# Complex-decay attention and two MLPs in one kernel: weight-fold products, step tables and output stores placed anew

## What was changed

- The 64 fold products are spread otherwise: 40 in unit -2 (before: 42), and 9, 5, 3, 4, 3 in slots 0, 1, 3, 5, 7 of unit -1 (before: 7, 7, 4, 4 in slots 0 to 3). The rows' copies and stores move with them.
- Behind chunk 0, `scatter_last(0)` (the rows of chunk 2) is issued ahead of the stores of x. All six stores of chunk 0 and three of chunk 2's six are issued by ScalarE. As `store_x` stands in ScalarE's program for each chunk, ScalarE waits there for `y_low` each time.
- `CHAIN` becomes two tables, one for ScalarE and one for VectorE, which SyncE follows as well.
- The weight pieces come in another order, and their loads and splits stand in other slots. Piece 4 is loaded behind chunk 2, not behind chunk 1.
- In unit 0, S of the second chunk moves from slot 8 to 9. In the later units the stages move from TK 1, 5, 9, S 2, 6, 10, YU 4, 8, 12 to TK 1, 5, 8, S 2, 6, 10, YU 3, 7, 11.

```diff
--- before.py
+++ after.py
@@ -289,31 +289,34 @@
         units = range(-2, NU)
         PADS = 12
 
-        ORDER_W = (0, 1, 4, 2, 5, 6, 3, 7)
-        HIGH_W = dict(zip(((-1, 7), (-1, 8), (-1, 9), (0, 0), (0, 1), (0, 2), (0, 4), (0, 8)), ORDER_W))
-        LOW_W = dict(zip(((-1, 7), (-1, 8), (-1, 9), (0, 2), (0, 3), (0, 4), (0, 5), (0, 9)), ORDER_W))
+        ORDER_W = (0, 1, 4, 3, 5, 2, 6, 7)
+        HIGH_W = dict(zip(((-1, 5), (-1, 7), (-1, 11), (-1, 14), (0, 1), (0, 2), (0, 4), (0, 8)), ORDER_W))
+        LOW_W = dict(zip(((-1, 8), (-1, 11), (-1, 12), (0, 2), (0, 3), (0, 4), (0, 5), (0, 9)), ORDER_W))
 
         def w_ready(i):
 
             return ORDER_W.index(i) + 1
 
-        CHAIN = {-1: (None, 0, 0, 0, 1, 2, 3, 4, 5, 6, 8, 9, 16, 17),
-                 0: (3, 4, 5, 6, 7, 8, 9, 10, 11, 12, 13, 14, 15, 15),
-                 1: (0, 1, 2, 3, 4, 5, 6, 7, 8, 9, 10, 11, 12, 13)}
-
-        def steps(u, sl):
+        CHAIN_ACT = {-1: (None, 0, 0, 0, 1, None, 3, None, None, 8, 9, 9, None, None),
+                     0: (4, 4, 5, 5, 7, None, 9, None, None, 13, 14, 15, None, None),
+                     1: (0, None, 2, 3, 4, None, 6, None, None, 8, 10, 13, None, None)}
+        CHAIN_DVE = {-1: (None, 0, None, 0, 1, 3, 4, 5, 6, 8, 8, 9, 16, 17),
+                     0: (None, 5, None, 7, 8, 9, 10, 11, 13, 13, 14, 15, 15, 15),
+                     1: (None, 1, None, 3, 4, 5, 6, 7, 8, 10, 11, 11, 13, 15)}
+
+        def steps(u, sl, chain):
 
             if u == -2:
                 return [(0, sl)] + [(1, 0)] * (sl == FT1 - 1)
             if u + 2 >= NU:
                 return []
-            late = [(u + 1, t) for t, at_ in enumerate(CHAIN.get(u - 1, ())) if at_ == FT1 + sl]
-            return late + [(u + 2, t) for t, at_ in enumerate(CHAIN[min(u, 1)]) if at_ == sl]
+            late = [(u + 1, t) for t, at_ in enumerate(chain[min(u - 1, 1)]) if at_ == FT1 + sl] if u >= 0 else []
+            return late + [(u + 2, t) for t, at_ in enumerate(chain[min(u, 1)]) if at_ == sl]
 
         W4 = x2_sb
 
-        W3_MM = {-2: {5: 40, 12: 2}, -1: {0: 7, 1: 7, 2: 4, 3: 4}}
-        W3_COPY = {(-2, 12): (0, 1, 2, 3, 4), (-1, 1): (5,), (-1, 2): (6,), (-1, 3): (7,)}
+        W3_MM = {-2: {5: 40}, -1: {0: 9, 1: 5, 3: 3, 5: 4, 7: 3}}
+        W3_COPY = {(-2, 14): (0, 1, 2, 3, 4), (-1, 2): (5,), (-1, 3): (6,), (-1, 7): (7,)}
         assert sum(sum(n.values()) for n in W3_MM.values()) == FT2 * FT2
         w3_banks = acc + hb
 
@@ -321,13 +324,13 @@
                     + [(i, j) for i in range(len(w3_banks), FT2) for j in range(FT2)])
 
 
-        STAGE = {-1: ((0, 3, 6), (1, 4, 7), (2, 5, 8)), 0: ((3, 7, 11), (4, 8, 12), (6, 10, 13))}
+        STAGE = {-1: ((0, 3, 6), (1, 4, 7), (2, 5, 8)), 0: ((3, 7, 11), (4, 9, 12), (6, 10, 13))}
 
         def chunk(u, sl, stage):
 
             if not -1 <= u < NU - 1:
                 return None
-            at_ = STAGE.get(u, ((1, 5, 9), (2, 6, 10), (4, 8, 12)))[("TK", "S", "YU").index(stage)]
+            at_ = STAGE.get(u, ((1, 5, 8), (2, 6, 10), (3, 7, 11)))[("TK", "S", "YU").index(stage)]
             return CPU * (u + 1) + at_.index(sl) if sl in at_ else None
 
         def scattered(f, b, r):
@@ -374,6 +377,23 @@
         def mlp_n(u, sl):
 
             return FT1 * u + sl if u >= 0 else None
+
+        X_ON_ACT = {0: (0, 6), 2: (3, 6)}
+
+        def store_x(eng, g, first, end):
+
+            u, j = divmod(g, CPU)
+            eng.wait_ge(s["y_low"], g + 1)
+            y = yHL[:, :].bitcast(F32).rearrange("p (b n) -> p b n", n=P)
+            x = xv(u).bitcast(F32)[:, :, j * P:(j + 1) * P]
+            moves = ((x[0:D, 0:6, :], y[0:D, 0:6, :]),
+                     (x[D:D2, 0:6, :], y[YM:YM + D, 0:6, :]),
+                     (x[D2:P, 0:2, :], y[0:P - D2, 6:8, :]),
+                     (x[D2:P, 2:4, :], y[YM:YM + P - D2, 6:8, :]),
+                     (x[D2:D2 + 16, 4:6, :], y[P - D2:D, 6:8, :]),
+                     (x[D2 + 16:P, 4:6, :], y[YM + P - D2:YM + D, 6:8, :]))
+            for dst, src in moves[first:end]:
+                eng.dma_start(dst, src).then_inc(s[f"x_dma{u % 2}"], 16)
 
         def store_x2(sp, u):
             sp.wait_ge(s["mlp1_out_act"], 2 * (u + 1))
@@ -702,23 +722,6 @@
                 sp.dma_start(w3o_dram[i * P:(i + 1) * P, :], w3_row[:, (i % W3_SLOTS) * DM:(i % W3_SLOTS + 1) * DM]
                              ).then_inc(s[f"w3_row_stored{i % W3_SLOTS}"], 16)
 
-            def store_x(g):
-
-                u, j = divmod(g, CPU)
-                if g == CPU:
-                    for i in range(W3_SLOTS):
-                        sp.wait_ge(s[f"w3_row_stored{i}"], 16 * len(range(i, FT2, W3_SLOTS)))
-                sp.wait_ge(s["y_low"], g + 1)
-                y = yHL[:, :].bitcast(F32).rearrange("p (b n) -> p b n", n=P)
-                x = xv(u).bitcast(F32)[:, :, j * P:(j + 1) * P]
-                done = s[f"x_dma{u % 2}"]
-                sp.dma_start(x[0:D, 0:6, :], y[0:D, 0:6, :]).then_inc(done, 16)
-                sp.dma_start(x[D:D2, 0:6, :], y[YM:YM + D, 0:6, :]).then_inc(done, 16)
-                sp.dma_start(x[D2:P, 0:2, :], y[0:P - D2, 6:8, :]).then_inc(done, 16)
-                sp.dma_start(x[D2:P, 2:4, :], y[YM:YM + P - D2, 6:8, :]).then_inc(done, 16)
-                sp.dma_start(x[D2:D2 + 16, 4:6, :], y[P - D2:D, 6:8, :]).then_inc(done, 16)
-                sp.dma_start(x[D2 + 16:P, 4:6, :], y[YM + P - D2:YM + D, 6:8, :]).then_inc(done, 16)
-
             load_a(0)
             sp.dma_start(cst[:, 0:2 * P + 3], consts).then_inc(s["constants_dma"], 16)
             for j in range(FT2):
@@ -733,37 +736,39 @@
                 load_w(i)
             for u in units:
                 for sl in range(FT1):
-                    if (u, sl) == (-1, 5):
-                        for i in range(len(w3_banks), FT2):
-                            store_w3(i)
                     if (g := chunk(u, sl, "YU")) is not None:
-                        store_x(g)
-                        if g % CPU == 0:
+                        if g == 0:
+                            scatter_last(0)
+                            for i in range(len(w3_banks)):
+                                store_w3(i)
+                        if g == CPU:
+                            for i in range(W3_SLOTS):
+                                sp.wait_ge(s[f"w3_row_stored{i}"], 16 * len(range(i, FT2, W3_SLOTS)))
+                        store_x(sp, g, 0, X_ON_ACT.get(g, (6, 6))[0])
+                        if g > 0 and g % CPU == 0:
                             scatter_last(g // CPU)
                         if g + 2 < NC:
                             load_v(g + 2)
-                        if g == 1:
-                            load_w(4)
+                        if g == 0:
+                            load_w(2)
+                            load_w(3)
                         if g == 2:
-                            for i in range(5, PIECES):
+                            for i in range(len(w3_banks), FT2):
+                                store_w3(i)
+                            for i in range(4, PIECES):
                                 load_w(i)
                     if (g := chunk(u, sl, "TK")) is not None and g + CPU < NC:
                         if g % CPU == 1:
                             load_pair(g // CPU + 1)
                         if g % CPU == 2:
                             load_last(g // CPU + 1)
-                    for p, t in steps(u, sl):
+                    for p, t in steps(u, sl, CHAIN_DVE):
                         if t == 11 and p + 1 < NU:
                             load_a(p + 1)
                         if t == 13:
                             for c in range(2):
                                 for i in range(2):
                                     scatter_pair(sp, p, c, i)
-                            if p == 0:
-                                for i in range(len(w3_banks)):
-                                    store_w3(i)
-                                for i in (2, 3):
-                                    load_w(i)
                     if sl == 2 and u >= 1:
                         store_x2(sp, u - 1)
                     if u == NU - 1 and sl == 8:
@@ -1060,7 +1065,7 @@
                         high_g(n)
                         if sl == 1 and u > 0:
                             evac_x2_act(act, u - 1)
-                        for p, t in steps(u, sl):
+                        for p, t in steps(u, sl, CHAIN_ACT):
                             pre(p, t)
                     if (g := chunk(u, sl, "TK")) is not None and not last_of_batch(g):
                         act.wait_ge(s["kT_psum"], 2 * carried(g) + 1)
@@ -1076,8 +1081,9 @@
                             act.wait_ge(s["y_low"], g)
                             act.wait_ge(s[f"x_dma{(g - 1) // CPU % 2}"], x_landed(g - 1))
                         act.copy(yv(0), bP[:, :].rearrange("p (i n) -> p i n", n=P)).then_inc(s["y_high"], 1)
```

(3 more changed lines are left out.)

## What the kernel has to compute

```python
# attention: batch 4, heads 8, sequence 768, head width 48
for t in range(S):
    S_re, S_im = ar*S_re - ai*S_im + outer(k[t], v[t]), ar*S_im + ai*S_re   # a = (ar, ai), magnitude capped at 0.999
    y[t] = q[t] @ S_re
x = y as (3072 tokens, 384)
# first MLP: w_in 384x2048, w_out 2048x384
h = x @ w_in
x = (h * clip(h + 3, 0, 6) / 6) @ w_out
# second MLP: w1, w2 384x1024, w3 1024x1024, w_out 1024x384
out = (((x @ w1) * (x @ w2)) @ w3) @ w_out
```

## The kernel as it stood

| what | value |
|---|---|
| time, median of 3 runs (lowest, highest) | 930.41 us (930.38, 932.6) |
| the profiled execution: time, span | 932.32 us, 930.5 us |
| PE busy | 880.1 us (95%) |
| PEld busy | 809.7 us (87%) |
| DVE busy | 496.5 us (53%) |
| ACT busy | 431.7 us (46%) |
| POOL busy | 71.6 us (8%) |
| granted TensorE clock, mean | 0.984 |

### Its profile

The page is one execution under the profiler, slowest core; times in us unless marked ns, Lnnn a source line. Parts: engine busy times, 40 slices in busy tenths (PEclk is TensorE's granted clock), DMA queues, the critical chain, the costliest instruction groups (busy, mean ns, idle before and its releaser), DMA issues.

```text
span 930.5 us, 14826 instructions
## 1 busy us (share of the span) xinstructions
PE 880.1 (95%) x5721; PEld 809.7 (87%) x5721; DVE 496.5 (53%) x797; ACT 431.7 (46%) x653; POOL 71.6 (8%) x64
## 2 busy tenths in 40 slices
PE   6976988899999999999999999999999999999996
PEld 3656988899998989998989999998888888888886
DVE  5787797597687687786786443732121211111111
ACT  6756755746755755755664333732121222222211
POOL 1000000000000000000000000002122121312221
PEclk9997999999999999999999999999999999999998
DMA  9678334343344343343332316110020202010001
GB/s 349 196 216 291 62 105 119 86 110 112 88 112 119 91 115 114 84 121 111 88 112 67 89 43 236 45 50 11 1 68 1 68 1 69 1 49 19 7 28 36
DMA packets 65754, 85.86 MB, mean 92 GB/s; under 512 B 8209, under 2 KB 51857, under 8 KB 65681
## 3 DMA queue, kind: packets, MB, share of 16 engines
q1 hardware_dynamic: 65680, 84.87, 30.4%
HBM read 45.22 MB, written 11.01 MB: 60 GB/s over the span
## 4 chain that ended last, share of the span: by engine, by line
PE 58%; DVE 13%; ACT 12%; issue 9%; SPq 6%; DMA 2%; DVEq 0%; ACTq 0%
PE hb L954 11%; PE hb L813 9%; PE acc L833 9%; PE acc L976 8%; PE bQ L954 5%; PE bR L954 5%; PE acc L907 3%; DVE g_sb L1269 3%; SPq L348 3%; PE bP L976 3%; ACT t_sb L1058 2%; DVE x_sb L1159 2%; DVE gL L1222 2%; PE hb L907 1%; PE bR L863 1%
## 5 line engine op out<-in xcount | busy, mean ns | idle before, releaser
L813 PE MATMUL hb<-xHL,winH 128*128 128x384 f32 x768 | 163.3, 348 | 9.1 <-DMA xHL<-yHL 8.8
L813 PEld LDWEIGHTS hb<-xHL,winH 128*128 128x128 f32 x768 | 134.4, 192 | 11.8 <-DMA xHL<-yHL 9.6
L1048 ACT CAST gH<-g_sb 128x384 fp32r<-128x384 f32 x128 | 65.8, 514 | 157.2 <-DVE g_sb L1269 157.2
L833 PE MATMUL acc<-gH,woutH 128*128 128x384 f32 x384 | 129.7, 338 | 8.8 <-DVE gL L1222 3.9
L1360 POOL TENSOR_TENSOR pL<-p_sb,pH 128x512 fp32r<-128x512 f32 x48 | 67.0, 1395 | 847.4 <-ACT pH L1109 847.4
L833 PE MATMUL acc<-gH,woutL 128*128 128x384 f32 x384 | 129.1, 336 | 0.0
L833 PE MATMUL acc<-gL,woutH 128*128 128x384 f32 x384 | 128.9, 336 | 0.0
L1269 DVE SCALAR_TENSOR_TENSOR g_sb<-t_sb,hb 128x384 f32<-128x384 f32 x128 | 71.0, 554 | 97.8 <-ACT t_sb L1058 92.1
L1058 ACT ACTIVATE t_sb<-hb,cst 128x384 f32<-128x384 f32 x128 | 74.1, 579 | 63.6 <-PE hb L813 63.3
L813 PE MATMUL hb<-xHL,winL 128*128 128x384 f32 x384 | 88.4, 338 | 0.0
L833 PEld LDWEIGHTS acc<-gH,woutH 128*128 128x128 f32 x384 | 72.3, 188 | 11.3 <-issue 8.1
(11 more groups left out here) (152 smaller groups left out, 1593.0 us busy)
## 6 DMA issues: line engine op xcount, KB each, us to landing
F<-QKc SPq DMA_DIRECT2D x48, 146.2 KB, 3.1
F<-QKs SPq DMA_DIRECT2D x48, 146.2 KB, 3.1
xHL<-yHL SPq DMA_DIRECT2D x48, 144.0 KB, 2.7
QKs<-in_qk_x_dram SPq DMA_DIRECT2D x8, 768.0 KB, 5.7
AR<-in_a_re_x_dram SPq DMA_DIRECT2D x8, 576.0 KB, 3.9
AI<-in_a_im_x_dram SPq DMA_DIRECT2D x8, 576.0 KB, 5.2
v_sb<-in_v_dram SPq DMA_DIRECT2D x24, 192.0 KB, 2.6
x_dram<-x_sb SPq DMA_DIRECT2D x24, 192.0 KB, 2.1
```

The source lines that it names most:

```text
L813: mm = pe.matmul(o, w[:, kk * DF1 + ft * P:kk * DF1 + (ft + 1) * P], xv(u)[:, 2 * kk + part, :], start=(i == 0), stop=(i == 8))
L833: mm = pe.matmul(acc[m][:, 0:UNIT], w[:, ft * DM + m * P:ft * DM + (m + 1) * P], gg[:, (n % 3) * UNIT:(n % 3 + 1) * UNIT], start=(ft == 0 ...
L1048: act.copy(gH[:, (n % 3) * UNIT:(n % 3 + 1) * UNIT], g_sb[:, :]).then_inc(s["hswish_high"], 1)
```

## Measured

The edit saved 0.58% of the run time.

The changed kernel takes 925.04 us (median of 4 runs, 924.92 to 925.46) where the kernel before took 930.39 us beside it: ratio 0.9942, 95% interval 0.9924 to 0.996. The profiled execution took 925.46 us with a span of 923.7 us, so the two traces differ by 6.8 us, somewhat more than the medians do; the trace of the kernel before is of an execution of 932.32 us.

The account below looks back on a forecast made before the run. TensorE works almost without a break from 200 us, so the gain must come from its idle time, some 50 us of 930.5 us. 930.4 - 1.5 - 1.0 - 2.5 = 925.4 us, 80% range 919.0 to 931.5.

Parts of the forecast that it names:

- The steady term: Steady units: transposes wait 3.9 us from 200 us on; with later waits for Kc relaxed as well, 2.5 us booked.
- The term of unit -1: Unit -1: one split fewer in unit 0's first steps and a warmer clock, against 3.3 us back; 1.5 us booked.
- the output copy of chunk 2: Unit -1, at 75.84 us before: about 3.5 us earlier, 2.8 from the Ks wait, the rest from products at full clock.
- x is not the last thing waited for: Unit -1: from 75.84 us the chain runs over ScalarE's steps and the weight splits to 91.57 us.
- 3.3 us of stores, wait and exponentials: ScalarE behind chunk 2's output copy: exponentials, 1.8 us stores, 0.7 us VectorE wait, one 1.48 us split ahead; 3.3 us back.
- x itself: Chunk 2 of unit -1: x some 5 us earlier, because two queues share its six stores at 0.61 us each.
- The term of unit 0: Unit 0: the second chunk's scores get one more slot, worth about 1 us.
- The way to slower: ScalarE reaches its first relu late, 4 us lost, plus y_low waits in every chunk: 934 us; chance of slower 0.14.
- The late load of piece 4: Piece 4's split waits for a load starting only behind chunk 2's stores, delaying ScalarE's first relu; 4 us lost there.
- The waits for y_low: Waits for VectorE's y_low in every chunk, part of the 934 us case; no separate size given.

## Afterwards

### Why the time was predicted and its parts were not

**The sum.** Forecast were 925.4 us, from 1.5 us in unit -1, 1.0 us in unit 0 and 2.5 us in the steady units. Measured were 925.04 us beside 930.39 us (ratio 0.9942, 0.9924 to 0.996). The total was right by luck: none of the three terms came out. The steady part (stages and step tables of units 1 and later) was worth 7.7 us where it stood alone, unit 0 nothing, and unit -1 alone cost 2.9 us; the errors cancelled.

**The main cause.** The gain is made in units 1 to 5 alone, and by two changes together: attention's stages moved and the steps of the decays moved with them. With only their stages and step tables changed the kernel took 923.52 us beside 931.21 us (ratio 0.9919, 0.9899 to 0.994). Neither half does it: the stages alone gave 932.0 us (1.0016, 1.0002 to 1.003), the tables of units 0 and later alone 931.22 us (1.0024, 1.0006 to 1.0042).

The stages take TensorE's waits at the transposes (3.9 us) and scores (3.1 us) of the trace before away. But with the old table 7.2 us of waits for gL, the low part of a hidden tile, come in their place, 6.4 us of them in slot 14. The outputs of chunk 2 now stand in slot 11, where ScalarE first does step 11 of the decays, a sine and a table load. VectorE waits 2.61 us for ScalarE's copy of the outputs, and then does step 12, 3.5 us, ahead of the gL that slot 14 needs. With steps 12 and 13 moved one and two slots later as well, VectorE still waited 2.61 us, but TensorE's waits for gL fell to 1.1 us and the kernel took 929.34 us (0.9989, 0.9979 to 0.9999).

The larger part hangs on two steps of ScalarE. With its steps 9 and 11 put back in slots 9 and 11, and all else of units 0 and later as changed, the time went from 923.78 us (0.9939) to 932.1 us (1.0014), and TensorE waited 7.7 us for gL, in slot 13 above all. The trace divides one such wait of 1.77 us: some 1.3 us come from step 9, whose exponentials hold back a relu that VectorE waits for, and 0.45 us from step 11 ahead of the output copy. The two steps were not tried one by one, so this division is read from the trace and not shown by a run.

In the other direction, with the new tables and the old stages, ScalarE's step 9 and VectorE's step 8 share slot 8 with outputs of chunk 1, and the transposes right behind waited up to 2.3 us, 7.1 us in all. This too is read from the trace and was not isolated.

**The steady term was too small.** The prediction read 3.9 us of waits at the transposes, added something for the copies of k, and booked 2.5 us. The part was worth 7.7 us alone. The prediction booked less than the waits at the transposes, though those at the scores (3.1 us), for gL at the units' ends (2.9 us) and for x (0.5 us) go too: of 10.4 us of waits behind 176 us the kernel with only this part keeps 2.6 us, which is 7.8 us less, and the full change keeps 4.3 us. And it took the stages for the cause and did not name the tables, which decide if the waits go or only move.

**The term of unit -1 had the wrong sign.** A gain of 1.5 us was forecast from the output copy of chunk 2, said to come 3.5 us earlier. It came 3.0 us earlier (72.88 us for 75.84 us), so this step was nearly right, and the reasoning that x is not the last thing waited for was right too. What failed is the next step, from the copy to the first relu. The timeline of ScalarE after:

```profile
72.88 0.59 ACT L1083 CAST yHL<-bP 128x512 fp32r<-128x512 f32 x1 [0.93 <-DMA xHL<-yHL]
74.22 2.21 ACTq L396 DMA_DIRECT2D xHL<-yHL  x3
...
84.80 1.47 ACT L420 CAST woutH<-woutL_raw 128x1536 fp32r<-128x1536 f32 x1
86.18 1.48 ACT L420 CAST winH<-winL_raw 128x1536 fp32r<-128x1536 f32 x1
87.56 0.57 ACT L1063 ACTIVATE t_sb<-hb,cst 128x384 f32<-128x384 f32 x1
```

The forecast counted 3.3 us of stores, wait and exponentials behind the copy and one split taken away. There is a second split of 1.48 us ahead of the first relu, which it only credited to the slots behind. So the relu comes at 87.56 us where it came at 85.60 us, and the first product with gL 1.2 us later. Nor was x the end of the wait for the first MLP product: it ended with the low part of the first weight piece at 82.33 us, which now stands behind VectorE's part of step 10. x itself was forecast some 5 us earlier; by the last store's issue at 75.78 us and the 2.9 us that the slowest of the six took to land, it was there by 78.7 us, an estimate, for 82.3 us before. Run alone, the changes in unit -1 made the kernel slower, 933.45 us (1.0036, 1.0018 to 1.0055). On top of the steady part this loss isn't clear of the noise: the ratio is 0.9939 (0.9922 to 0.9956) without them and 0.9942 with them.

The fold products do fill gaps, but the largest gap of the unit is larger than before: 9.22 us ahead of the first MLP product, for 5.60 us. The stores on ScalarE's queue are also not free of charge where they stand. This is again ScalarE after, then TensorE:

```profile
51.36 4.11 ACTq L396 DMA_DIRECT2D xHL<-yHL  x6
...
55.89 0.41 ACT L1075 COPY Kc<-bQ 128x288 f32<-128x288 f32 x1
...
56.64 1.13 PE L868 MATMUL bQ<-F 128*128 128x128 f32 x8 [1.97 <-ACT Kc L1077]
```

Six issues hold ScalarE for 4.11 us, the copy of k stands behind them, and TensorE waits 1.97 us for it.

**The term of unit 0 came out at nothing.** 1.0 us was booked for one more slot ahead of a chunk's scores. The first tile of unit 1 is indeed 2.3 us earlier in the trace, but unit 1 then opens with a wait of 3.22 us in its second slot, where the kernel before waits 2.68 us for x2's copies one slot later, and its stretch gets longer: in the two kernels that differ in unit 0 alone it takes 72.7 us (228.47 - 155.81) for 69.9 us (229.22 - 159.31). VectorE and TensorE after:

```profile
158.42 1.82 DVE L1212 TENSOR_TENSOR QKc<-QKs,W 128x768 f32<-128x768 f32 x2
160.15 1.82 DVE L1215 TENSOR_TENSOR QKs<-QKs,W 128x768 f32<-128x768 f32 x2
161.89 1.02 DVE L1219 TENSOR_TENSOR QKc<-QKs,W 128x384 f32<-128x384 f32 x2
162.83 1.02 DVE L1221 TENSOR_TENSOR QKs<-QKs,W 128x384 f32<-128x384 f32 x2
163.77 0.55 DVE L1228 TENSOR_TENSOR gL<-g_sb,gH 128x384 fp32r<-128x384 f32 x1
...
164.46 0.66 PE L838 MATMUL acc<-gH,woutH 128*128 128x384 f32 x1 [3.22 <-DVE gL L1228]
```

Steps 12 and 13 stand in one slot, gL behind both. With unit 0 left old the kernel took 923.52 us (0.9919), with it new 923.78 us (0.9939); the intervals overlap, so no gain shows, and no certain loss.

**The way to slower** named two things. The late load of piece 4 did not hold ScalarE up: its split follows the step ahead of it without a pause at 84.80 us. The waits for y_low are long in ScalarE's own time, 29.7 us from 170 to 570 us, but without those that serve no store the kernel took 926.82 us (0.9958, 0.994 to 0.9975), no less than with them.

### What to carry to other kernels

Where several engines run through the same slots in program order, a stage can't be moved without its neighbours in the same slot: look at what each engine does ahead of the hand-over, not only at the wait that you mean to remove. Keep long steps of a helper engine out of the slots in which it makes a link of a chain over three engines, and look a few slots back: most of the one wait that was followed to its root here began with a step four slots ahead of it. Test a change of many parts by halves in both directions, since here each half of the useful part alone made the kernel no faster and a third part, tested alone, made it slower.

### What the runs showed of the hardware

A table load of ScalarE takes 1.28 us in every row here, and the next instruction starts 1.29 us behind its start (287.05 to 288.34 us). The Trainium skill, page "ScalarE: Activation LUTs", section "What ACT_TABLE_LOAD costs", gives the same 1283 ns for the load. By its sum of about 2.66 us with a drain, as an estimate, step 11 would hold ScalarE for 1.4 us longer than the 2.48 us that passed between 285.86 and 288.34 us; page and trace differ here, and the trace decides.

DMA issues cost ScalarE about what they cost SyncE, 0.69 us each (4.11 us for six) and 0.74 us each (2.21 us for three), beside 0.59 to 0.71 us for the six stores of chunk 0 on SyncE in the kernel before. From 51.36 to 55.47 us, while the six last, ScalarE computes nothing.

After TensorE's wait of 3.22 us in unit 1 its granted clock was 0.57 from 164 to 168 us, and a product with 384 columns took 0.53 us there for 0.33 us, near the lower of the two levels (1.2 GHz). From the first of the nine products of that slot to the work behind them it is 3.0 us (164.46 to 167.48 us), in the first slot of the unit 1.6 us (157.96 to 159.52 us). So this wait costs more than its own length.

The windows of the kernel after (us, then busy time of PE, PEld, DVE, ACT and POOL, granted clock, DMA share, GB/s):

```profile
160.00:164.00 4.00, 1.24 (x8) 0.92 (x6) 4.00 (x8) 1.07 (x2) 0.00 (x0) 1.00 0.98 348
164.00:168.00 4.00, 3.54 (x14) 3.48 (x15) 1.43 (x3) 2.99 (x4) 0.00 (x0) 0.57 0.91 135
```
